# Seven of sixteen output steps of a unit as plain products

**Profiler page.** How to read it: one execution, slowest core, us unless ns; L and a number is a source line. 1 busy time by engine, 2 the same in 40 slices (tenths; PEclk the granted TensorE clock), 3 DMA queues, 4 the chain that set the end, 5 groups by cost and what they waited for, 6 DMA issues and landing times.

```text
span 2403.6 us, 32589 instructions
## 1 busy us (share of the span) xinstructions
PE 2226.2 (93%) x11464; PEld 1893.2 (79%) x11464; DVE 1818.5 (76%) x2469; ACT 1363.7 (57%) x2173; POOL 1555.8 (65%) x1083
## 2 busy tenths in 40 slices
PE   9998899989989989989989989988998998998996
PEld 8876778778778778778887777877877877877886
DVE  6778976886796796687696697687588578679577
ACT  6545655655655665565565565565465465465463
POOL 2578765765765766676676576576476476576556
PEclk9999999999999999999999999999999999999998
DMA  9877666566467466566676566566556646646654
GB/s 345 283 271 280 221 225 201 193 241 212 153 245 217 163 223 217 179 234 206 211 270 193 199 205 238 155 228 216 182 185 240 186 169 237 203 154 229 211 196 158
DMA packets 290627, 515.17 MB, mean 214 GB/s; under 512 B 200992, under 2 KB 208416, under 8 KB 290464
## 3 DMA queue, kind: packets, MB, share of 16 engines
q1 hardware_dynamic: 281536, 477.46, 58.8%
q0 software_dynamic: 6352, 33.82, 3.7%
q10 hardware_dynamic: 2576, 1.80, 0.2%
HBM read 461.64 MB, written 51.38 MB: 213 GB/s over the span
## 4 chain that ended last, share of the span: by engine, by line
PE 61%; DVE 27%; issue 5%; ACT 4%; POOL 2%; DMA 0%; ACTq 0%; DVEq 0%; SPq 0%; POOLq 0%
PE up L1942 35%; PE x_acc L1942 12%; PE acc L1942 11%; DVE t_even L1717 5%; DVE v_in L1717 4%; PE x_acc L1969 3%; DVE g L1727 3%; DVE t_even L1720 2%; DVE v_in L1706 2%; DVE up L1612 2%; DVE up L1619 1%; DVE func_out L1696 1%; DVE up L1621 1%; ACT held L1112 1%; ACT held L1118 1%
## 5 line engine op out<-in xcount | busy, mean ns | idle before, releaser
L1942 PE MATMUL up<-vt_hi,ring 128*128 128x512 f32 (+1 forms) x1848 | 564.7, 387 | 0.0
L856 POOL TENSOR_TENSOR g_lo<-func_out,g_hi 128x512 fp32r<-128x512 f32 (+1 forms) x253 | 314.6, 1269 | 352.5 <-ACT g_hi L1155 350.4
L1607 DVE TENSOR_TENSOR held<-up,held 128x512 f32<-128x512 f32 (+1 forms) x204 | 138.2, 677 | 351.5 <-PE up L1942 331.3
L1942 PE MATMUL up<-x_hi,ring 128*128 128x512 f32 (+1 forms) x1296 | 403.3, 393 | 0.0
L1942 PE MATMUL up<-vt_lo,ring 128*128 128x512 f32 (+1 forms) x924 | 365.5, 396 | 40.3 <-ACT held L1112 29.8
L1942 PEld LDWEIGHTS up<-vt_hi,ring 128*128 128x128 f32 x1848 | 348.1, 188 | 61.3
L1942 PE MATMUL x_acc<-g,ring 128*128 128x256 f32 (+1 forms) x2280 | 315.6, 288 | 59.5 <-POOL g L888 59.3
L888 POOL TENSOR_TENSOR g<-v_in,g 128x1024 fp32r<-128x1024 f32 (+1 forms) x96 | 233.6, 2433 | 211.3 <-ACT g L1252 211.3
L1942 PEld LDWEIGHTS x_acc<-g,ring 128*128 128x128 f32 x2280 | 296.2, 195 | 77.5 <-POOL g L888 71.8
L888 POOL TENSOR_TENSOR g<-t_even,g 128x1024 fp32r<-128x1024 f32 (+1 forms) x96 | 235.2, 2450 | 152.2 <-ACT g L1252 152.2
L1942 PE MATMUL up<-x_lo,ring 128*128 128x512 f32 (+1 forms) x648 | 263.0, 406 | 59.1 <-DVE func_out L1696 34.4
(11 more groups left out here) (298 smaller groups left out, 4513.1 us busy)
## 6 DMA issues: line engine op xcount, KB each, us to landing
ring<-w_sums SPq DMA_DIRECT2D x264, 896.0 KB, 5.5
ring<-u_records SPq DMA_DIRECT2D x132, 896.0 KB, 6.5
d_ring<-d_records SPq DMA_DIRECT2D x70, 512.0 KB, 5.9
ring<-w_plain SPq DMA_DIRECT2D x24, 512.0 KB, 4.6
qk_in<-in_q SPq DMA_DIRECT2D x29, 384.0 KB, 4.4
u_records<-g POOLq DMA_DIRECT2D x12, 896.0 KB, 11.4
out_rows<-out_sb SPq DMA_DIRECT2D x160, 64.0 KB, 2.2
qk_in<-in_k SPq DMA_DIRECT2D x26, 384.0 KB, 5.5
```

What stands on the lines that cost most here:

```text
L856: pool.tensor_tensor(g1_lo[:, i, tail(w)], func_out[:, i, 0:w], g1_hi[:, i, tail(w)].bitcast(F32), ALU.subtract).then_inc(g_lo_made, 2 if ...
L1607: dve.tensor_tensor(u2, up[B_][:, cut], held[:, HELD_A, cut], ALU.add).then_inc(summed, 1)
L1942: mm = pe.matmul(psum, a, b, start=start and n == 0, stop=stop and n == 2, skip_group_check=shared_bank)
```

**Old kernel.**

| | before |
|---|---|
| time, median of 3 (lowest to highest) | 2404.61 us (2403.38 to 2406.61) |
| the profiled execution | 2405.39 us, span 2403.6 us, granted clock 0.984 |
| TensorE matmul busy | 2226.2 us (93%), 11464 matmuls |
| VectorE busy | 1818.5 us (76%) |
| GpSimd busy | 1555.8 us (65%) |
| ScalarE busy | 1363.7 us (57%) |
| DMA | 515.17 MB, mean 214 GB/s |

**Task.**

```python
qn = q / (norm(q, axis=1) + 1e-6);  kn = k / (norm(k, axis=1) + 1e-6)     # B, N, C = 2, 6016, 256
a = softmax(kn.transpose(0, 2, 1) @ qn / tau)                             # 256 x 256 for each batch
x = (v @ a).reshape(12032, 256)
x = (sigmoid(x @ w_gate) * (x @ w_val)) @ w_out                           # inner width 1536
h = x @ w2_in                                                             # inner width 2048
return (h - tanh(h)) @ w2_out                                             # 12032 x 256, float32
```

**Modification.** Steps 0, 3, 7, 8, 10, 12 and 14 of each unit, and all of the last unit's second half, become plain: G's 256 x 512 piece is split into a high and a low part as it stands, and four products of 512 columns are run with the four blocks of the weights (`o_half`, once for each half of the output's columns). No T sums are made for these steps. Their weights are new records in DRAM (`o_plain`), stored at the start. The other nine steps keep seven products; T4 changes its sign, and the accumulators are laid out so that both kinds of steps add into the same banks. GpSimd makes the low parts of plain steps (`lo_of_plain`) in both halves; VectorE keeps making the low parts of G for summed steps in the second half. The sums at the unit's end are eight in place of seven. The last half needs no sums at its end and is transposed from the accumulators (`turn_last` in place of `sum_and_turn_last`).

```diff
+    PLAIN_O = (0, 3, 7, 8, 10, 12, 14)
+    SUMMED_O = tuple(n for n in range(BOTH) if n not in PLAIN_O)
...
+        def is_plain(t, k):
+            return k in PLAIN_O or (t == TILES - 1 and k >= PAIRS)
...
+            def lo_of_plain(t, k, w):
+                whole = g_source(t, k)[:, W - w:W + w].rearrange("p (c n) -> p c n", c=2)
+                pool.wait_ge(p_hi_made, BOTH * t + k + 1)
+                pool.tensor_tensor(plain_part(k, LO)[:, :, tail(w)], whole,
+                                   plain_part(k, HI)[:, :, tail(w)].bitcast(F32), ALU.subtract
+                                   ).then_inc(p_lo_plain, 1)
...
-                for m in range(1, PAIRS):
-                    first_t_of(t, m - 1, w)
-                    lo_of_g(t, m - 1, w)
-                    if nxt and m in VT_AT:
-                        lo_of_vt(t, VT_AT.index(m))
-                    lo_of_t(t, m - 1, w)
-                lo_of_g(t, PAIRS - 1, w)
+                for k in range(PAIRS - 1):
+                    if is_plain(t, k):
+                        lo_of_plain(t, k, w)
+                    else:
+                        first_t_of(t, k, w)
+                        lo_of_g(t, k, w)
+                        lo_of_t(t, k, w)
+                    if nxt and k == VT_STEP - 1:
+                        lo_of_vt(t, 2)
+                        lo_of_vt(t, 3)
                 for k in range(PAIRS - 1, BOTH):
-                    lo_of_t(t, k, w)
+                    if is_plain(t, k):
+                        lo_of_plain(t, k, w)
+                    else:
+                        lo_of_t(t, k, w)
...
+                if is_plain(t, k):
+                    whole = flat[:, W - w:W + w].rearrange("p (c n) -> p c n", c=2)
+                    act.activation(plain_part(k, HI)[:, :, tail(w)], whole, ACT.Copy
+                                   ).then_inc(p_hi_made, 1)
+                    return
...
-                for k in range(PAIRS + 1, PAIRS + 5):
-                    sums_and_lo(t, k, w)
+                lo_of_g(t, PAIRS + 1, w)
+                sums_of_g(t, PAIRS + 3, w)
+                lo_of_g(t, PAIRS + 3, w)
                 add_val(n, 0, nxt)
-                sums_and_lo(t, PAIRS + 5, w)
-                sums_and_lo(t, PAIRS + 6, w)
+                sums_of_g(t, PAIRS + 5, w)
+                lo_of_g(t, PAIRS + 5, w)
                 products_of(t + 1, 0, nxt)
-                sums_and_lo(t, PAIRS + 7, w)
+                sums_of_g(t, PAIRS + 7, w)
+                lo_of_g(t, PAIRS + 7, w)
...
+            def o_half(t, k, w, h):
+                rows = slot_of("O", t, k)[:, 0:4 * C].rearrange("p (l o c) -> p l o c", l=2, o=4)
+                weights = [rows[:, part] for part in (HI, LO)]
+                g = [plain_part(k, part) for part in (HI, LO)]
...
+                for c in range(2):
+                    a = ((A11, A12), (3, A22))[h][c]
+                    mm = product3(acc[h][:, 0:w], both(weights, ALL, a), both(g, ALL, c, tail(w)),
+                                  first and c == 0, k % PAIRS == PAIRS - 1 and c == 1,
+                                  shared_bank=True)
+                return mm
...
+                if is_plain(t, k):
+                    pe.wait_ge(p_lo_plain, plain_no(t, k) + 1)
+                    mm = o_half(t, k, w, 0)
```

More of the change, by code:

```diff
@@ L230, in pair_part, with plain_part @@
             return parts_of(g2[k % G2_SLOTS], part)
+        def plain_part(k, part):
+            half = PRODUCTS * (W // 2)
+            return g2[k % G2_SLOTS][:, half * part:half * part + 2 * W].rearrange(
+                "p (c n) -> p c n", c=2)
         def blocks_of_rows(rows):
@@ L304, in pair_sums, with copy_count, summed_no, plain_no @@
                          for psum in (acc[0], acc[1], x2_acc[0], x2_acc[1]) for n in range(2))
-        COPY_ORDER = [(acc[0], 0, 2), (acc[1], 1, 1), (x2_acc[0], 2, 2), (x2_acc[1], 3, 2)]
+        COPY_ORDER = [[(x2_acc[0], 2), (x2_acc[1], 3), (acc[0], 0), (acc[1], 1)],
+                      [(acc[0], 0), (x2_acc[0], 2), (x2_acc[1], 3), (acc[1], 1)]]
+        def copy_count(t, s, psum):
+            places = [psum is other for other, _ in COPY_ORDER[s]]
+            return 4 * sub_no(t, s) + places.index(True) + 1
+        def is_plain(t, k):
+            return k in PLAIN_O or (t == TILES - 1 and k >= PAIRS)
+        def summed_no(t, k):
+            return len(SUMMED_O) * t + SUMMED_O.index(k)
+        def plain_no(t, k):
+            return len(PLAIN_O) * t + [n for n in range(BOTH) if is_plain(t, n)].index(k)
+        def sums_buffer(k):
+            return t_sums[SUMMED_O.index(k) % 2]
+        SUMMED_FIRST = sum(n < PAIRS for n in SUMMED_O)
+        SUMMED_SECOND = len(SUMMED_O) - SUMMED_FIRST
+        def first_half_no(t, k):
+            return SUMMED_FIRST * t + SUMMED_O.index(k)
+        def second_half_no(t, k):
+            return SUMMED_SECOND * t + SUMMED_O.index(k) - SUMMED_FIRST
         def g_source(t, k):
@@ L348, in attn_two_mlp_kernel @@
         comb_stored = [sem(f"comb_stored{n}") for n in range((SUMMED + PAIRS) // 2)]
+        o_stored = [sem(f"o_stored{n}") for n in range(PAIRS // 2)]
         plain_stored = sem("plain_stored")
@@ L585, in store_s_parts, with store_o_plain @@
                                  u_sums_stage(n, r).bitcast(F32)).then_inc(u_s_stored[n], 16)
+            def store_o_plain(q):
+                first = 2 * (q - P_COMBS)
+                records = o_plain[first:first + 2].rearrange("r p h f -> p h r f")
+                sp.wait_ge(comb_split, q + 1)
+                for part in (HI, LO):
+                    singles = two_records(comb_out(q), part)[:, :, A11:A22 + 1]
+                    sp.dma_start(records[:, part, :, 0:3 * P],
+                                 singles.rearrange("p r o c -> p r (o c)").bitcast(F32)
+                                 ).then_inc(o_stored[q - P_COMBS], 16)
+                    sp.dma_start(records[:, part, :, 3 * P:4 * P], lower_out(q, part).bitcast(F32)
+                                 ).then_inc(o_stored[q - P_COMBS], 16)
             def store(t, b, s, w):
@@ L812, in lo_of_piece @@
                                               hi[:, r, A12:A22 + 1].bitcast(F32), ALU.subtract)
+                if q >= P_COMBS:
+                    last = pool.tensor_tensor(lower_out(q, LO), comb_lower(q),
+                                              lower_out(q, HI).bitcast(F32), ALU.subtract)
                 last.then_inc(w_split, 1)
@@ L860, in first_t_of @@
             def first_t_of(t, m, w):
-                half = w // 2
+                half, n = w // 2, SUMMED_O.index(m)
                 flat = g_source(t, m)
                 pool.wait_ge(g_made, g_place(t, m, C_))
-                if m >= 2:
-                    pool.wait_ge(t_lo_made, BOTH * t + m - 1)
-                    pool.wait_ge(t_hi_made, BOTH * t + m - 1)
+                if n >= 2:
+                    pool.wait_ge(t_lo_made, summed_no(t, m) - 1)
+                    pool.wait_ge(t_hi_made, summed_no(t, m) - 1)
                 else:
@@ L872, in first_t_of @@
                 g12_g21 = flat[:, W - half:W + half].rearrange("p (o c) -> p o c", o=2)
-                pool.tensor_tensor(t_sums[m % 2][:, 0:2, 0:half], g11, g12_g21, ALU.subtract
+                pool.tensor_tensor(sums_buffer(m)[:, 0:2, 0:half], g11, g12_g21, ALU.subtract
                                    ).then_inc(t_first_pool, 1)
@@ L886, in lo_of_t @@
                 hi, lo = pair_part(k, HI), pair_part(k, LO)
-                pool.wait_ge(t_hi_made, BOTH * t + k + 1)
-                pool.tensor_tensor(lo[:, T1:T4 + 1, half_tail(half)], t_sums[k % 2][:, :, 0:half],
+                pool.wait_ge(t_hi_made, summed_no(t, k) + 1)
+                pool.tensor_tensor(lo[:, T1:T4 + 1, half_tail(half)], sums_buffer(k)[:, :, 0:half],
                                    hi[:, T1:T4 + 1, half_tail(half)].bitcast(F32), ALU.subtract
@@ L896, in lo_of_x2_t @@
                 pool.wait_ge(x2_t_hi, 4 * t + n + 1)
+                if t == 0 and n == 0:
+                    for q in (COMBS - 2, COMBS - 1):
+                        pool.wait_ge(comb_stored[q], 16)
+                        pool.wait_ge(o_stored[q - P_COMBS], 16 * 4)
                 pool.tensor_tensor(x2_lo[:, slot, tail(w)], source,
@@ L1250, in hi_of_t @@
                 half = w // 2
-                act.wait_ge(t_sums_made, BOTH * t + k + 1)
+                act.wait_ge(t_sums_made, summed_no(t, k) + 1)
                 act.activation(pair_part(k, HI)[:, T1:T4 + 1, half_tail(half)],
-                               t_sums[k % 2][:, :, 0:half], ACT.Copy).then_inc(t_hi_made, 1)
+                               sums_buffer(k)[:, :, 0:half], ACT.Copy).then_inc(t_hi_made, 1)
             def hi_of_vt(t, n):
@@ L1297, in both_subs @@
                     hold_d(p_steps, p_copied, n, w, *before, SEAM_M5)
-                    if nxt and m in VT_AT:
-                        hi_of_vt(t, VT_AT.index(m))
+                    if nxt and m == VT_STEP:
```

(84 more changed lines are left out.)

174 lines of the change are left out of this document (64 added, 110 removed).

**Predicted.** TensorE, busy for 93% of the span, was taken to set the end. The sum was 2404.6 - 44 - 9 + 19 = 2370.6 us; predicted 2370 us, between 2340 and 2400, with chance 0.79 for faster.

**After the run.**

| | before | after |
|---|---|---|
| time, median of 4 | 2405.02 us | 2229.76 us (2229.45 to 2231.57) |
| the profiled execution | 2405.39 us, span 2403.6 us | 2229.89 us, span 2228.0 us, granted clock 0.995 |

What follows compares the result with a forecast made beforehand.

Steps and rivals of the forecast that it cites:

- TensorE's extra work: On TensorE: 88 plain steps at 2.72 us against 2.50 us for seven products, 0.22 us each, adding 19 us.
- The direct waits on GpSimd's subtraction: In the output steps, TensorE's waits for GpSimd's low parts of T: 44 of 59.3 us would go.
- I estimate that 44 of the 59.3 us go, and that VectorE ... gives back 9 of the 34.4 us: TensorE's waits: 44 us less for GpSimd's low parts of T, 9 us less for VectorE's G through fewer sums.
- gets two steps of TensorE, about 5.2 us: Second half: each summed step has a plain neighbour, giving the T chain about 5.2 us instead of one step.
- The extra stores at the start cost nothing: At the kernel's start: storing the additional weight records was counted as 0 us in the sum.
- The way to a slower end: Plain steps' GpSimd subtraction takes over the wait; the 19 us stand alone, about 2423 us; chance of slower 0.14.

**Why the prediction was wrong.**

The main cause of the measured 175 us is the T chain itself: the sums T1 to T4 of G's blocks on VectorE and GpSimd, their high parts on ScalarE, their low parts on GpSimd. With this chain left out at the seven steps and TensorE's matmuls as before, the kernel took 2231.5 us, against 2229.8 us for the whole change and 2404.1 us before. Why it is that expensive is shown for the second half of a unit, the stretch with ten of its sixteen chains, where the change gained 107 us: VectorE's sums stand still while GpSimd subtracts. With GpSimd held as long by fills that read nothing, all sixteen chains in place, this stretch fell from 692.8 to 599.6 us over the kernel and the time to 2317.3 us. In the first half, with the other six chains, where the change gained 75 us, the fills gained nothing and a subtraction cut to an eighth of its columns gained 34 us (kernel time 2250.2 us): there the cost is shared by GpSimd's own time in the chain and the standstill in a way that no run shows.

- **TensorE's extra work, forecast at 19 us: right, within 3 us.** A plain step runs its twelve matmuls of 512 columns in 2.72 us. With every matmul at the undisturbed distance to the next start (medians of the traces: 0.227 us for 512 columns, 0.206 for 448, 0.120 for 256, 0.112 for 224) all matmuls take 2097.1 us before and 2113.4 us after, 16.3 us more.
- **The direct waits on GpSimd's subtraction, 44 us less forecast: right in place, nearly in size.** They were 59.3 us before and are 9.4 us after, 20.8 us with those on the new subtraction: 38.5 us less.
- **"I estimate that 44 of the 59.3 us go, and that VectorE ... gives back 9 of the 34.4 us": this is the step that failed.** It took one line of waits, the direct one for GpSimd, as nearly all that the chain costs. The other lines were the same chain, seen through engines that work in order: VectorE's and ScalarE's other work stood in line behind the T chain, so TensorE waited for G and for banks of `up` not yet emptied. TensorE's waits for VectorE's G (34.4 and 11.4 us), for its sums into `up` (9.3 and 5.6 us) and for ScalarE's copies (29.8 us) are 90.5 us together, and 0.6 us of them are left. The prediction gave 9 us for them. The stretch of a unit with the second layer's products into `up`, where the waits for G lie, became 75 us shorter over the twelve units; with only the chains of steps 8, 10, 12 and 14 dropped, it kept its length (59.9 us in a late unit) and the kernel took 2307.3 us.
- **The turning time was not worked out.** The prediction said that with a plain neighbour the chain "gets two steps of TensorE, about 5.2 us", but not what it needs: 4.46 us from one subtraction to the next, which fits into 5.2 us but not into the 2.50 us of one step's matmuls. That number would have shown that before the change the second eight steps could not run at TensorE's pace. It was to be had from the timeline before: the same VectorE sum takes 0.42 us beside an idle GpSimd and 2.5 us beside its subtraction.
- **What no term held: waits that count as busy, and the clock.** Beyond the undisturbed distances between starts, TensorE lost 296.9 us before and 104.7 us after. These 192 us, less the 16 us of added matmuls, are the 176 us that the change gave. Of the 192 us, 124 are idle time between matmuls. Another 24 are matmuls stretched at a granted clock of 0.5 (79.7 us of the span stood there before, 22.3 us after). The last 44 lie at full clock in time counted as busy: a matmul is counted until its modelled end, 0.39 us for 512 columns that start every 0.23 us, so a short wait behind it shows as work. The prediction added up listed waits, and so left these 68 us out.
- **"The extra stores at the start cost nothing": wrong by 5 to 7 us.** The first second-layer product starts at 231.3 us in place of 224.1 (224.4 to 226.3 us in five changed copies of the kernel before, which store nothing extra). It waited for the first load of weights into the ring, which SyncE issued later (issues of SyncE, start us, us, before and then after):

```profile
217.82 2.52 SPq L613 DMA_DIRECT2D ring<-w_plain  x2
```

```profile
217.08 0.37 SPq L623 DMA_DIRECT2D o_plain<-g  x1
217.49 0.47 SPq L626 DMA_DIRECT2D o_plain<-x_lo  x1
218.00 0.57 SPq L623 DMA_DIRECT2D o_plain<-g  x1
218.62 0.49 SPq L626 DMA_DIRECT2D o_plain<-x_lo  x1
...
222.77 2.69 SPq L655 DMA_DIRECT2D ring<-w_plain  x2
```

  That the new stores in this queue are the cause is argued from this order; no run took them away alone.
- **The way to a slower end, that a plain step only moves the wait onto its own subtraction:** 11.4 us of that kind exist, in 14 waits, not enough to matter.

**What to carry to other kernels.**

Where several engines pass a tile round, find the time that one turn takes, as the distance between two starts of the same instruction in the timeline, and hold it against the bottleneck's time for a step; a line of waits gives only what the last link shows, and in-order queues show the rest under other names. Compare the fastest and the slowest instance of one instruction: a VectorE sum that takes six times as long beside a GpSimd subtraction (2.5 against 0.42 us) is a wait that no view of waits lists, since it counts as busy. An elementwise chain that feeds cheaper matmuls can cost more than the matmuls it saves: here 16 us of matmuls bought 175 us.

**What the runs showed of the hardware.**

How far VectorE is stopped. Instances of one sum of before (minimum, median and maximum ns), for the first eight steps (`func_out`) and for both buffers of the others (`g_kept`):

```profile
L1717 DVE TENSOR_TENSOR t_even<-func_out,t_even x48: 835/1130/2036, 238.9 to 2349.3; 128x256 f32<-128x256 f32 x40, 128x224 f32<-128x224 f32 x8
...
L1717 DVE TENSOR_TENSOR t_even<-g_kept,t_even x48: 391/2489/2516, 294.9 to 2386.1; 128x256 f32<-128x256 f32 x40, 128x224 f32<-128x224 f32 x8
L1717 DVE TENSOR_TENSOR v_in<-g_kept,v_in x48: 391/425/2476, 302.3 to 2390.6; 128x256 f32<-128x256 f32 x40, 128x224 f32<-128x224 f32 x8
```

Not every sum is stopped. Of the 80 sums of 256 columns with `g_kept`, 40 started while GpSimd subtracted; they took 2.47 to 2.52 us and ended 0.28 us behind it. The other 40 met no GpSimd operation and took 0.42 us. The same line after the change:

```profile
L1782 DVE TENSOR_TENSOR t_even<-func_out,t_even x36: 381/415/493, 249.3 to 2186.1; 128x256 f32<-128x256 f32 x30, 128x224 f32<-128x224 f32 x6
...
L1782 DVE TENSOR_TENSOR t_even<-g_kept,t_even x22: 392/2496/2607, 301.6 to 2057.2; 128x256 f32<-128x256 f32 x20, 128x224 f32<-128x224 f32 x2
```

In the first eight steps no sum takes longer than 0.5 us any more. In the second eight the summed steps are still stopped, up to 2.6 us, but each has a plain step beside it that needs no sum.

All of these sums read two operands in SBUF. VectorE's additions that read one operand from PSUM kept their 0.68 us beside GpSimd's subtractions. And fills, which read nothing, stopped no sum: in the run with fills as long as the subtraction, 49 sums with `g_kept` started during a fill and took 0.39 to 0.43 us. The Trainium skill, page "SBUF — State Buffer", section "Who interferes with whom", has a rule for this: a VectorE instruction with two inputs in SBUF contends with a GpSimd instruction that reads SBUF, not with one that only writes it. The Trainium skill, same page, section "Summary: rules for kernel authors", adds that the second to issue is blocked until the first finishes. The traces agree: 2.5 us beside the subtraction, to 0.28 us behind its end, and 0.42 us beside the fill.

TensorE's granted clock fell in the last unit before the change, where the waits for GpSimd are longest. Two stretches of it in the view of windows (columns as above), and six matmuls of 224 columns in each (timeline of TensorE):

```profile
2363.60:2377.10 13.50, 9.90 (x79) 8.97 (x77) 13.29 (x15) 6.01 (x9) 8.74 (x6) 1.00 0.74 267
2377.20:2387.40 10.20, 6.09 (x27) 5.86 (x28) 7.43 (x8) 2.45 (x4) 8.27 (x7) 0.50 0.00 0
```

```profile
2374.95 0.93 PE L1942 MATMUL x_acc<-g,ring 128*128 128x224 f32 x6 [1.16 <-POOL g L888]
...
2383.54 1.62 PE L1942 MATMUL x_acc<-g,ring 128*128 128x224 f32 x6 [3.99 <-POOL g L888]
```

Before the clock fell at 2377.2 us TensorE had been busy for 9.9 of 13.5 us, with waits of 0.73, 1.16 and 1.16 us for GpSimd, and it was waiting again when the clock fell; the wait of 3.99 us came after the fall. The six matmuls took 0.93 us at a granted clock of 1.00 and 1.62 us at 0.50, the lower of the two levels (1.2 instead of 2.4 GHz).
